# Attention start, first projection and fp16 values rearranged: maxima over four banks, tile 0 after the last scores, GpSimd for ScalarE

### What does this kernel compute?

```python
# q, k, v: (4, 8, 1152, 64) float32
q_pool = q.reshape(B, H, S // 2, 2, D).mean(axis=3)            # 576 queries a head
scores = scale * q_pool @ k.T
attn = exp(scores - max(scores)); attn = attn / (sum(attn) + 1e-9)
x = (attn @ v) -> (2304, 512)
h = x @ w_in                                                   # (2304, 1024)
solu = h * exp(h - max(h)) / (sum + 1e-9)
out = (((solu - mean) / sqrt(var + 1e-6)) * g_ln) @ w_out      # (2304, 512)
```

### What does the change do?

For head 0 alone: VectorE's fills move ahead of its split of the queries; the copies of the middle third of the transposed queries go from ScalarE to VectorE; the maxima use four banks (two more from `st_ps[1]`) in place of two; of the five small DMAs that move the maxima, two are issued by ScalarE. GpSimd's split of the keys of head 1 waits until the queries are split. The first half of `project_in` of tile 0 moves from the middle of the last head's step to the beginning of the next, directly ahead of the second half. For every head, the fp16 copy of the scaled values is written by GpSimd, between its two other operations on v, and no longer by ScalarE. The prologue of SyncE's program is unrolled over 8 heads in place of 4.

```diff
--- before.py
+++ after.py
@@ -269,6 +269,12 @@
 
             return st_ps[0][:, c - 1, :] if first_pair(m) and c > 0 else tr_ps
 
+        def maxima_bank(m, o):
+
+            if first_pair(m):
+                return (smax_ps[0], smax_ps[1], st_ps[1][:, 0, :], st_ps[1][:, 1, :])[o % 4]
+            return smax_ps[(NCH * QT * m.j + o) % 2]
+
         def scores_of(n, t):
             return st_ps[(KT * n.j + t) % 2][:, :, 0:QH]
 
@@ -303,7 +309,7 @@
                 if n.within(0, HEADS):
                     r, s = n.j % 2, n.j % UH
                     sp.wait_ge(m_ready, n.count(lambda m: m + 1))
-                    for j in range(QT):
+                    for j in range(3 if first_pair(n) else QT):
                         rows = P if j < FULL else HALF
                         sp.dma_start(qT_low[HALF:HALF + 1, s, j * P:j * P + rows].bitcast(fp32),
                                      neg_max[0:rows, r, j:j + 1],
@@ -330,7 +336,7 @@
                     sp.dma_start(qT_high[0:D, s:s + 2, :].bitcast(fp32),
                                  qT_high[D:P, s:s + 2, :].bitcast(fp32)).then_inc(q_doubled[s // 2], 16)
 
-            steps(sp, load, 0, UH, HEADS - UH, HEADS + 4, UH)
+            steps(sp, load, 0, 2 * UH, HEADS - UH, HEADS + 4, UH)
 
             sp.wait_ge(scored, KT * HEADS)
             for c in range(KF // 2):
@@ -379,6 +385,8 @@
                     return
                 r = m.j % 2
                 rows = k_raw[:, r, :].rearrange("p (t d) -> p t d", d=D)
+                if m.j == 1 and isinstance(m.i, int):
+                    pool.wait_ge(q_split, 1)
                 pool.wait_ge(k_loaded[r], m.count(lambda h: 16 * (h // 2 + 1)))
                 if m.within(2, HEADS):
                     pool.wait_ge(k_turned, m.count(lambda h: NCH * (h - 1)))
@@ -419,6 +427,10 @@
                     pool.wait_ge(v_split, m.count(lambda h: h))
                 pool.sem_inc(pool_pass, 1)
                 nc.gpsimd.tensor_scalar(v_scaled[:, :, :], v_raw[:, r], scale, 1.0, ALU.mult, ALU.mult).then_inc(v_full, 1)
+                if m.within(2, HEADS):
+                    pool.wait_ge(pv_done, m.count(lambda h: QT * (h - 1)))
+                pool.sem_inc(pool_pass, 1)
+                nc.gpsimd.tensor_scalar(high, v_raw[:, r], scale, 1.0, ALU.mult, ALU.mult).then_inc(v_rounded, 1)
                 pool.wait_ge(v_full, m.count(lambda h: h + 1))
                 pool.wait_ge(v_rounded, m.count(lambda h: h + 1))
                 nc.gpsimd.tensor_tensor(low, v_scaled[:, :, :], high, ALU.subtract).then_inc(v_split, 1)
@@ -511,6 +523,8 @@
                 if not m.within(0, HEADS):
                     return
                 s = m.j % UH
+                if c == 1 and first_pair(m):
+                    return
                 act.wait_ge(q_turned, m.count(lambda h: NCH * (h // 2) + c + 1))
                 if m.within(UH, HEADS):
                     act.wait_ge(scored, m.count(lambda h: KT * (h - 2)))
@@ -559,16 +573,16 @@
                 nc.scalar.activation(p32.rearrange("p (g c) -> p g c", g=2), scores_of(n, t), ACT.Exp,
                                      scale=SM_SCALE).then_inc(exped, 1)
 
-            def round_v(m):
-
-                if not m.within(0, HEADS):
-                    return
-                r = m.j % 2
-                act.wait_ge(v_scale_ready, m.count(lambda h: h + 1))
-                if m.within(2, HEADS):
-                    act.wait_ge(pv_done, m.count(lambda h: QT * (h - 1)))
-                nc.scalar.activation(v_parts[:, r, :, D:2 * D], v_raw[:, r], ACT.Copy,
-                                     scale=v_scale[:, m.j % UH:m.j % UH + 1]).then_inc(v_rounded, 1)
+            def move_first_maxima(n):
+
+                if not first_pair(n):
+                    return
+                act.wait_ge(m_ready, 1)
+                for j in range(3, QT):
+                    rows = P if j < FULL else HALF
+                    act.dma_start(qT_low[HALF:HALF + 1, 0, j * P:j * P + rows].bitcast(fp32),
+                                  neg_max[0:rows, 0, j:j + 1],
+                                  allow_slow_non_contiguous=True).then_inc(m_moved[0], 16)
 
             def place_x(x):
                 act.wait_ge(x_turned, x.count(lambda t: t + 1))
@@ -595,7 +609,7 @@
 
             def step(n):
 
-                round_v(n)
+                move_first_maxima(n)
                 if n.j % 2 == 0:
                     place_q(n + 2, 0)
                 exp_high(n, 0)
@@ -669,6 +683,15 @@
         @block.vector
         def _(dve):
 
+            nc.vector.memset(qT_low[HALF:P, :, :].bitcast(fp32), SHIFT_PART)
+            for part in (p_high, p_low):
+                nc.vector.memset(part[:, :, KT * SQ:KT * SQ + HALF], 0.0)
+            nc.vector.memset(averaging[:, :], 1.0 / P)
+            nc.vector.memset(v_parts[:, :, :, VW - 1:VW], 1.0)
+            nc.vector.memset(chunk_max[:, :, :, :], 0.0)
+            nc.vector.memset(kT_one[HALF:P, :, :].bitcast(fp32), 1.0).then_inc(fills, 1)
+            dve.wait_ge(fills, 1)
+
             dve.wait_ge(q_loaded[0], 16)
             nc.vector.tensor_tensor(q_sum[:, :, :], q_raw[:, 0, :, 0, :], q_raw[:, 0, :, 1, :],
                                     ALU.add).then_inc(q_pooled, 1)
@@ -678,14 +701,18 @@
             nc.vector.tensor_tensor(q_parts[:, :, 0:D], q_sum[:, :, :], q_parts[:, :, D:2 * D].bitcast(fp32),
                                     ALU.subtract).then_inc(q_split, 1)
 
-            nc.vector.memset(qT_low[HALF:P, :, :].bitcast(fp32), SHIFT_PART)
-            for part in (p_high, p_low):
-                nc.vector.memset(part[:, :, KT * SQ:KT * SQ + HALF], 0.0)
-            nc.vector.memset(averaging[:, :], 1.0 / P)
-            nc.vector.memset(v_parts[:, :, :, VW - 1:VW], 1.0)
-            nc.vector.memset(chunk_max[:, :, :, :], 0.0)
-            nc.vector.memset(kT_one[HALF:P, :, :].bitcast(fp32), 1.0).then_inc(fills, 1)
-            dve.wait_ge(fills, 1)
+            def queries_of_first(buffer, rows):
+                return buffer[rows, 0:2, CH * HALF:2 * CH * HALF].rearrange("p h (t c) -> p h t c", c=HALF)
+
+            def turned_first(rows):
+                return st_ps[0][rows, 0, 0:CW].rearrange("p (t h c) -> p h t c", h=2, c=HALF)
+
+            dve.wait_ge(q_turned, 2)
+            dve.wait_ge(q_placed, 1)
+            nc.vector.tensor_copy(queries_of_first(qT_low, slice(0, D)), turned_first(slice(0, D)))
+            nc.vector.tensor_copy(queries_of_first(qT_high, slice(0, D)), turned_first(slice(D, P)))
+            nc.vector.tensor_copy(queries_of_first(qT_high, slice(D, P)),
+                                  turned_first(slice(D, P))).then_inc(q_placed, 1)
 
             def reduce_scores(m, o):
 
@@ -695,7 +722,7 @@
                 rows = P if j < FULL else HALF
                 dve.wait_ge(smax_scored, m.count(lambda h: NCH * QT * h + o + 1))
                 nc.vector.reduce_max(chunk_max[0:rows, m.j % 2, j, c:c + 1],
-                                     smax_ps[(NCH * QT * m.j + o) % 2][0:rows, 0:CW], AX.X).then_inc(smax_reduced, 1)
+                                     maxima_bank(m, o)[0:rows, 0:CW], AX.X).then_inc(smax_reduced, 1)
 
             def finish_max(m):
 
@@ -930,9 +957,12 @@
                     else:
 
                         pe.wait_ge(q_doubled[m.j // 2 % 2], m.count(lambda h: 16 * (h // 4 + h // 2 % 2)))
-                if m.within(1, HEADS) or o >= 2:
+                if first_pair(m):
+                    if o >= 4:
+                        pe.wait_ge(smax_reduced, o - 3)
+                else:
                     pe.wait_ge(smax_reduced, m.count(lambda h: NCH * QT * h + o - 1))
-                nc.tensor.matmul(smax_ps[(NCH * QT * m.j + o) % 2][0:rows, 0:CW],
+                nc.tensor.matmul(maxima_bank(m, o)[0:rows, 0:CW],
                                  qT_high[:, m.j % UH, j * P:j * P + rows],
                                  kT_both[:, m.j % 2, c * CW:(c + 1) * CW],
                                  start=True, stop=True).then_inc(smax_scored, 1)
@@ -1037,6 +1067,7 @@
 
             def step(n):
 
+                begin_projections(n - 1, 1)
                 begin_projections(n - 1, 2)
                 begin_projections(n, 3)
                 turn_k(n + 1, 2)
@@ -1084,7 +1115,6 @@
                 score(n, 13)
                 begin_projections(n + 1, 0)
                 score_for_max(n + 2, 2)
-                begin_projections(n, 1)
                 weigh_values(n - 1, 9)
                 score_for_max(n + 2, 3)
                 weigh_values(n - 1, 10)
```

### What did one profiled run look like?

The page is one execution under the profiler, slowest core; times in us unless marked ns, Lnnn a source line. Parts: engine busy times, 40 slices in busy tenths (PEclk is TensorE's granted clock), DMA queues, the critical chain, the costliest instruction groups (busy, mean ns, idle before and its releaser), DMA issues.

```text
span 760.3 us, 21236 instructions
## 1 busy us (share of the span) xinstructions
PE 707.6 (93%) x7496; PEld 598.5 (79%) x7496; DVE 580.9 (76%) x1106; ACT 507.1 (67%) x924; POOL 371.0 (49%) x343
## 2 busy tenths in 40 slices
PE   2999999999999999999999999979899999999996
PEld 1678888888888888888888888867688888888884
DVE  5688988988989889888898898975765656565552
ACT  3499899898888998988889989874232222232421
POOL 2576866768658677686686775550101010100000
PEclk9999999999999999999999999998999999999998
DMA  4342243224322333234234422203001010101011
GB/s 155 93 111 64 80 101 105 80 62 109 109 62 78 95 101 84 62 108 110 62 105 112 130 75 48 49 2 112 14 14 29 14 28 14 28 14 28 14 28 28
DMA packets 41893, 51.68 MB, mean 68 GB/s; under 512 B 24768, under 2 KB 24768, under 8 KB 41856
## 3 DMA queue, kind: packets, MB, share of 16 engines
q1 hardware_dynamic: 41856, 51.18, 25.8%
HBM read 32.51 MB, written 4.72 MB: 49 GB/s over the span
## 4 chain that ended last, share of the span: by engine, by line
PE 61%; ACT 13%; DVE 13%; issue 11%; DMA 1%; ACTq 0%; DVEq 0%; POOL 0%; POOLq 0%; SPq 0%
PE h_ps L1014 12%; PE y_ps L1136 12%; PE smax_ps L935 8%; PE st_ps L959 7%; PE st_ps L960 5%; PE pv_ps L982 4%; PE pv_ps L984 4%; PE pv_ps L983 4%; ACT p_high L539 3%; DVE chunk_max L697 3%; DVE p_low L724 3%; ACT qT_low L525 2%; ACT p_pool L559 2%; ACT qT_high L529 2%; PE zt_ps L1116 2%
## 5 line engine op out<-in xcount | busy, mean ns | idle before, releaser
L697 DVE TENSOR_REDUCE chunk_max<-smax_ps 128x1 f32<-128x384 f32 (+1 forms) x480 | 247.8, 549 | 26.5 <-PE smax_ps L935 18.4
L435 POOL TENSOR_TENSOR p_low<-p_pool,p_high 128x576 f16<-128x576 f32 x128 | 165.6, 1298 | 132.1 <-ACT p_pool L559 132.0
L539 ACT ACTIVATE p_high<-st_ps 128x576 f16<-128x576 f32 x288 | 188.3, 654 | 57.4 <-PE st_ps L960 55.5
L959 PE MATMUL st_ps<-qT_high,kT_both 128*128 128x288 f32 x576 | 183.0, 331 | 14.0 <-DVE p_low L724 11.5
L935 PE MATMUL smax_ps<-kT_both,qT_high 128*128 128x384 f32 (+1 forms) x480 | 169.6, 384 | 2.8 <-DVE chunk_max L697 2.1
L982 PE MATMUL pv_ps<-v_parts,p_high 128*128 128x65 f16 x1440 | 159.1, 194 | 4.2 <-DVE x_all L758 4.2
L960 PE MATMUL st_ps<-qT_low,kT_one 128*128 128x288 f32 x576 | 162.4, 295 | 0.0
L983 PE MATMUL pv_ps<-v_parts,p_high 128*128 128x64 f16 x1440 | 156.9, 192 | 0.0
L984 PE MATMUL pv_ps<-v_parts,p_low 128*128 128x65 f16 x1440 | 156.0, 194 | 0.0
L982 PEld LDWEIGHTS pv_ps<-v_parts,p_high 128*128 128x128 f16 x1440 | 129.9, 98 | 29.9 <-issue 12.9
L959 PEld LDWEIGHTS st_ps<-qT_high,kT_both 128*128 128x128 f32 x576 | 108.6, 189 | 36.8 <-DVE p_low L724 24.1
(11 more groups left out here) (86 smaller groups left out, 1230.9 us busy)
## 6 DMA issues: line engine op xcount, KB each, us to landing
k_raw<-in_k SPq DMA_DIRECT2D x32, 288.0 KB, 3.4
q_raw<-in_q SPq DMA_DIRECT2D x16, 576.0 KB, 4.2
v_raw<-in_v SPq DMA_DIRECT2D x32, 288.0 KB, 3.3
kT_one<-kT_both SPq DMA_DIRECT2D x32, 288.0 KB, 4.2
out<-y_sb SPq DMA_DIRECT2D x36, 128.0 KB, 2.3
qT_high<-qT_high SPq DMA_DIRECT2D x15, 288.0 KB, 3.1
qT_low<-neg_max SPq DMA_DIRECT2D x128, 0.5 KB, 2.0
w_in_raw<-in_w_in SPq DMA_DIRECT2D x4, 512.0 KB, 5.0
```

The costliest lines, as they stand in the source:

```text
L435: nc.gpsimd.tensor_tensor(weights_of(p_low, r, t), p_pool[:, s, :], weights_of(p_high, r, t), ALU.subtract).then_inc(pool_low, 1)
L539: nc.scalar.activation(weights_of(p_high, r, t).rearrange("p (g c) -> p g c", g=2), scores_of(n, t), ACT.Exp, scale=SM_SCALE)
L697: nc.vector.reduce_max(chunk_max[0:rows, m.j % 2, j, c:c + 1], smax_ps[(NCH * QT * m.j + o) % 2][0:rows, 0:CW], AX.X).then_inc(smax_reduce ...
L959: nc.tensor.matmul(bank, kT_both[:, r, keys], qT_high[:, s, queries], start=True, stop=False)
```

### What were the times without the change?

| what | before |
|---|---|
| time, median of 3 runs | 762.34 us (761.9 to 762.42) |
| profiled execution: its time / its span | 762.14 us / 760.3 us |
| busy: PE, DVE, ACT, POOL | 707.6 (93%), 580.9 (76%), 507.1 (67%), 371.0 (49%) us |
| chain that ended last: PE, ACT, DVE, issue | 61%, 13%, 13%, 11% of the span |
| PE busy in 100 to 500 us | 382.06 of 400 us |
| PE busy in 0 to 10, 10 to 20, 20 to 30, 30 to 40 us | 0.43, 5.57, 8.60, 9.29 of 10 us each |
| PE busy in 500 to 530, 530 to 550 us | 24.11 of 30, 17.41 of 20 us |

### Faster or slower?

New time over old: 0.9838, so faster.

| what | before | after |
|---|---|---|
| time, median of 4 runs | 762.38 us (761.9 to 763.03) | 750.11 us (748.24 to 751.73) |
| ratio, 95% interval | | 0.9838 (0.9811 to 0.9864) |
| profiled execution: time / span | 762.14 / 760.3 us | 750.94 / 749.1 us |
| busy: PE, DVE, ACT, POOL | 707.6, 580.9, 507.1, 371.0 us | 703.1, 574.1, 487.7, 403.2 us |
| chain that ended last: PE, ACT, DVE, issue | 61, 13, 13, 11% | 65, 12, 10, 9% |

The kernel became 12.3 us faster (762.38 - 750.11). The spans of the two profiles differ by 11.2 us, and marks in the traces divide that. The marks are the starts of VectorE's `v_unscale`, one for each head.

What follows compares the result with a forecast made beforehand. The prediction saw three places bound differently: an ordering chain at the start, busy TensorE in the middle, TensorE's standstill and slow products at the end. 762.3 - 4.5 - 4.5 - 3 = 750.3 us; put at 750.5, range 744.5 to 757.

Steps and rivals of the forecast that it cites:

- the start: Head 0's opening chain up to its maxima: earlier first maximum plus quicker turns, about 4.5 us, with all later work shifting.
- the middle: All heads: ScalarE loses 24.7 us of work, but TensorE is busy 382 of 400 us, so about 3 us comes back.
- the end: Last scores to first y: filled standstill and quicker products of tile 0, 2.1 + 2.5, about 4.5 us.
- a way to a slower kernel: GpSimd's added operation holds up VectorE's low parts and maxima: 12 us over 32 heads, 770 us; slower by over 0.2%: 0.06.
- room for 0.75 us more a head: In every head, GpSimd's added 0.75 us fits into its waits for exponentials.
- an earlier first maximum: Head 0: quicker query split and fewer ScalarE copies ahead of the keys bring it some 2 us before 16.51.
- quicker turns: Head 0's 15 maxima: with four banks the turns between engines fall away, 9.9 us towards 7.7, 2.2 us more.
- a standstill of TensorE that is filled: Ahead of tile 0: the 2.12 us wait is filled with scores and weighing, 2.1 us.
- the quicker pace of the first projection's products: Tile 0's twelve matmuls taking 5.46 us may run like the second half's 2.88 us: 2.5 us.

### Why was the prediction right, and where its terms were not?

The time was forecast at 750.5 us and came to 750.11. The terms were -4.5 us at the start, -3 in the middle and -4.5 at the end; cut at the start of one VectorE operation of heads 1 and 31, the two traces give -3.5, -6.5 and -1.2. The sum held because the errors cancelled, which is luck.

**Main cause.** More than half of the gain comes from GpSimd writing the fp16 copy of v. With that part alone the kernel took 753.21 us against 761.67; between runs at the same granted clock it gave 6.2 to 7.2 us. It pays mostly because GpSimd's later operations of a head move back by 0.75 us. Before, in every second head, VectorE's low part of the exponentials waited for GpSimd's sum of queries and took 1.78 us (1.11 after the change, 0.75 where nothing holds it up), and TensorE waited some 0.6 us behind it: 7.2 us between 100 and 480 us, 0.2 after the change. With the copy written by both engines, so that only this shift was left, these waits were gone and the 13 heads that gain (4, 6, ... 28) became 6.5 us shorter, of 8.2 with the copy on GpSimd alone. With the copy left out, so that only ScalarE's relief was left, 6.4 of the 7.2 us of waits stayed and the 13 heads gained 0.8 us. In the whole time the shift alone gave 3.8 us and the relief alone 1.6, less than the 8.5 of both: without the relief the heads between grew by 2.8 us.

**The middle: the term that was mis-sized.** The prediction sized this term by ScalarE's 13% of the chain, "about 3 us". A share of the chain was taken for the worth of a part of it. ScalarE's relief alone gave 1.6 us in the time. What was missed is that moving an operation also moves what follows it on its new engine. The prediction did see that GpSimd can hold VectorE up, but only as a way to a slower kernel; here the added work moved the hold-up to a place where it costs less. That GpSimd had room for 0.75 us more a head was right: its idle time ahead of its low parts fell from 132.1 to 95.0 us.

**The start: right mechanism, one wait missed.** The prediction had an earlier first maximum and, with four banks, quicker turns. The first maximum came 2.1 us earlier, as forecast (2), and the maxima took 7.1 us from the first to the finish instead of 9.9 (forecast 7.7). But ScalarE's two of the five DMAs stood in its program behind a copy of keys that waits for TensorE. They were issued at 25.27 us, 3.6 us behind the finished maximum, and TensorE waited 2.53 us. With all five on SyncE the first score came 1.7 us earlier, and up to head 1 the start gave 5.0 us instead of 3.5. The second queue cost time instead of saving it.

**The end: near the forecast alone, mostly lost in company.** The prediction counted 2.1 us for a standstill of TensorE that is filled and 2.5 us for the quicker pace of the first projection's products. Moving tile 0's first half alone gave 4.9 us in the median, but much of it as clock: five of its six runs had a mean granted clock of 0.995 or more, which no run before had, and the one at 0.990 gained 1.8 us. In the whole change the end gave 1.2 us. Of the difference, 1.1 us is the same waiting between VectorE and GpSimd, seen from its bad side: with the copy on GpSimd, one of its low parts began 0.03 us ahead of VectorE's split of w_in, which then took 2.33 us instead of 1.23, and TensorE stood still for 3.6 us instead of 2.3. With ScalarE writing the copy again in the last head alone the split took 1.22 us. Another 1.2 us is the clock, by single profiles of each kernel. The prediction had the products run at the quick pace, and they did, 5.68 us for 24; but the scores and the weighing ahead of them ran at a granted clock of 0.50. The slow stretch was moved, not removed. A further 1.6 us lies in the first 24 products of the second projection, slow in some profiles and quick in others (7.32 and 5.69 us).

**What stays open.** Whether the clock falls before the first of the last head's scores or a moment later differs between profiles whose program is the same at that place, and no run shows why. Runs of one kernel lie up to 5 us apart, and the time goes with the mean granted clock: of 21 runs of the kernel before, 7 at 0.993 took 759.3 to 759.6 us and 14 at 0.989 or 0.990 took 761.5 to 762.6. Whether moving tile 0 makes the higher clock more frequent, six runs don't settle. The two runs that mended the whole change (ScalarE's copy in the last head; five DMAs on SyncE) came out 3.9 and 3.6 us lower in the median, more than the 1.1 and 1.5 us that their traces explain. The rest goes along with the mean clock, too: their runs at 0.983 to 0.985 took 747.5 to 749.9 us, against 748.2 to 751.7 of the whole change at 0.982 to 0.986, and those that made the median low had 0.988 to 0.993. What sets the clock of a run stays open. The unrolled prologue of SyncE and the later split of head 1's keys were not tried alone.

### What carries over to other kernels?

When an operation moves to another engine, look at what comes after it on that engine and beside it on VectorE: rows of one instruction with two durations (here 0.75 and 1.78 us) can show where the engines exclude each other, and a shift of under a microsecond can be worth more than the relief itself, in either direction. Two parts that pay alone should be looked at together at the place where they meet. A second DMA queue helps only if its engine reaches the issue in time, so look at what stands ahead of it in that engine's program.

### What did the runs show of the hardware?

Where VectorE's instruction takes two tiles from SBUF and GpSimd's two others, the one that began first ran at its own pace here and the other waited: a start 0.03 us behind GpSimd's cost VectorE 1.1 us, and where VectorE began 0.21 us ahead GpSimd's low part took 2.15 us instead of 1.27. VectorE's low part with one input in PSUM (`p_low<-st_ps,p_high`) never waited: in the kernel before all 96 took 0.74 to 0.76 us, though 79 of them overlapped such a GpSimd operation. VectorE's sum of queries at the start took 1.63 us beside GpSimd's key split and 0.76 us without it.

TensorE's clock fell around the standstill of 2.3 to 3.65 us ahead of the last head's scores in all profiles of the moved tile. In the whole change, windows from the standstill to the products (the clock is the third number from the right):

```profile
499.00:503.00 4.00, 0.35 (x5) 0.26 (x2) 3.97 (x4) 0.59 (x2) 1.39 (x2) 0.88 0.00 0
503.00:506.00 3.00, 3.00 (x26) 2.85 (x27) 2.78 (x4) 1.19 (x2) 0.00 (x0) 0.50 0.00 0
506.00:509.00 3.00, 3.00 (x40) 2.70 (x40) 1.92 (x3) 2.31 (x4) 1.49 (x1) 0.52 0.01 4
509.00:512.00 3.00, 3.00 (x20) 2.46 (x17) 1.57 (x4) 0.07 (x1) 0.10 (x1) 1.00 0.98 337
```

0.50 is the lower of the two levels, 1.2 GHz: score matmuls followed each other by 0.24 us there and by 0.13 us at 1.00. The Trainium skill, page "TensorE: Matmul & The Clock Gate", Part 1, says that one kernel has more or fewer slow matmuls from run to run. The runs of the kernel before agree, with mean granted clocks of 0.993 and of 0.989 to 0.990; the 7.32 and 5.69 us for the same 24 products are of two kernels. In the kernel before the column reads 1.00 from the start on, although the scores of 32.8 to 33.5 us follow each other by 0.24 us; there the durations, not the column, tell the level.
